# Three experts' first layers as seven half-size products a pair of feature blocks

## The edit

Two hidden blocks (a pair) of experts 1 to 3 are seen as a 2 x 2 matrix of weight blocks (two features blocks x two halves of the input) times a 2 x 2 matrix of x (two halves of the input x two halves of the chunk). The four output quarters are computed from seven products in place of eight, by the Winograd form of Strassen's scheme: three products use weights as they are, one a sum of two blocks, three sums of more; likewise for x. One product is 6 matmuls of 256 columns, so a pair takes 42 of these where it took 24 of 512 columns.

- VectorE makes the sums of x in expert 0; they are stored to DRAM, and each chunk's 7 forms are loaded from there again for each expert, one chunk ahead (`load_forms`).
- VectorE makes the sums of weights in two parts, put between its steps of a pair (`forms_in`: pairs 1 and 3 of an expert's last chunk for the next expert, pairs 1 and 2 of the first chunk for its own).
- Between the products ScalarE copies partial results out of PSUM and VectorE adds others to them (u1, c11, u2, w5, c22, c12).
- `down` of a pair comes between the products of the next pair.
- VectorE also adds the scaled y to `y_acc`, spread over the first pair and the start of the second of the next chunk; GpSimd does so for the last chunk alone.
- The probabilities are loaded a chunk at a time; the loops over experts and chunks are unrolled.

```diff
+HC = TC // 2
+YR = 2
+FORM = 4 * HC
+FORMS = 7
+XC = 2 * DB * TC
+XSPLIT = FORMS * FORM
...
@@ -423,12 +493,29 @@
             sp.wait_ge(x_split, PAIRS + NC - 1)
             sp.wait_ge(pv_done, KB * STEPS)
             sp.wait_ge(p_out, 32)
...
+            sp.dma_start(p_now[:], p_row(0)).then_inc(p_loaded, 16)
+            for piece in (FB, FB + 1):
+                piece_load(piece, piece % 2)
...
+            for piece in range(FB + 2, (E_N + 1) * FB):
+                e, f = (piece - 2) // FB, (piece - 2) % FB
+                if 1 <= e < E_N:
+                    sp.wait_ge(w_step, w_forms_of(e, f // 2) + W_FORM)
+                piece_load(piece, piece % 2)
...
-            def add_y(e, c):
-                n = NC * e + c
+            def add_last_y():
+                n = E_N * NC - 1
                 for d in range(DB):
                     gp.wait_ge(y_scaled, 4 + DB * n + d + 1)
-                    own_waits()
...
+            def next_pieces(e, scaled):
+                for p in range(FB // 2):
+                    for f in (2 * p, 2 * p + 1):
+                        up_piece(e, f)
+                    for f in (2 * p, 2 * p + 1):
+                        down_piece(e, f, scaled)
...
+            def load_p(n):
+
+                if n >= 1:
+                    act.wait_ge(y_scaled, 4 + DB * n)
+                    act.dma_start(p_now[:], p_row(n)).then_inc(p_loaded, 16)
...
+            def load_forms(use):
+
+                if use >= (E_N - 1) * NC:
+                    return
+                if use < 2:
+                    act.wait_ge(h_full, FB * (use + 2))
+                else:
+                    act.wait_ge(form_full, EVENTS * (FB // 2) * (use - 1))
+                act.wait_ge(forms_out[use % NC], 16 * 6)
+                for r in range(2):
+                    act.wait_ge(stage_out[r], 16 * (use % NC + 1))
+                split, base = (FORMS - 2) * FORM, use % 2 * XSPLIT
+                rest = form_tail[:] if use % 2 else x_all[:, split:XSPLIT]
+                act.dma_start(f32(x_all[:, base:base + split]), x_rows[use % NC, :, 0:split]).then_inc(slot_in[use % 2], 16)
+                act.dma_start(f32(rest), x_rows[use % NC, :, split:]).then_inc(slot_in[use % 2], 16)
...
+            def pair_hi(n, q, p):
+
+                even, odd = 2 * p, 2 * p + 1
+                act.wait_ge(form_full, EVENTS * q + 1)
+                act.wait_ge(g_lo_done, FB * n + even + 3)
+                act.activation(c_even[:, HC:TC], bank[:, p % 2, 0:HC], ACT.Copy).then_inc(u1_done, 1)
+                act.wait_ge(form_full, EVENTS * q + 3)
+                act.wait_ge(c12_done, 1 + q)
+                act.activation(u2, bank[:, p % 2, 0:HC], ACT.Copy).then_inc(u2_done, 1)
+                act.wait_ge(g_lo_done, FB * n + even + 4)
+                act.activation(c_odd, bank[:, 3, 0:HC], ACT.Copy).then_inc(w5_done, 1)
+                if p == 0:
+                    load_forms(n - NC + 1)
+                act.wait_ge(c22_done, q + 1)
+                act.wait_ge(g_used, FB * n + odd + 1)
+                act.activation(g_hi[:, odd % 4, HC:TC], c_odd, ACT.Relu)
+                act.wait_ge(c12_done, 1 + q + 1)
+                act.activation(g_hi[:, even % 4, :], c_even, ACT.Relu).then_inc(g_hi_done, 1)
+                act.wait_ge(form_full, EVENTS * q + 6)
+                act.activation(g_hi[:, odd % 4, 0:HC], bank[:, p % 2, 0:HC], ACT.Relu).then_inc(g_hi_done, 1)
...
+            def scale_y(n, d):
+                dve.wait_ge(g_used, 4 + FB * n + FB)
+                dve.wait_ge(p_loaded, 16 * (n + 1))
+                dve.wait_ge(y_added, min(DB * n + d + 1 + 4 - YR, DB + DB * (E_N * NC - 1)))
+                dve.tensor_tensor(y_part_of(n, d), bank[:, Y0 + d, :], p_now[:],
+                                  ALU.mult).then_inc(y_scaled, 1)
+
+            def add_y(n, d):
+                dve.wait_ge(y_zeroed, 1)
+                dve.wait_ge(y_scaled, 4 + DB * n + d + 1)
+                if n >= NC:
+                    dve.wait_ge(y_added, 4 + DB * (n - NC) + d + 1)
+                first = n % NC * TC + d * N_TOK
+                where = y_acc[:, first:first + TC]
+                dve.tensor_tensor(where, where, y_part_of(n, d), ALU.add).then_inc(y_added, 1)
...
+            def w_forms(e, p, part):
+
+                base = w_forms_of(e, p)
+                a11, a12, a21, a22 = (w_raw[r][:, k * HC:(k + 1) * HC] for r in range(2) for k in range(2))
+                s1 = [w_block(w, 2 * p + 1, 0) for w in (w_hi, w_lo)]
+                s2, s3, s4 = ([s[:, p, form, :] for s in (s_hi, s_lo)] for form in range(3))
+                a, b, d = form_a[:], form_b[:], form_c[:]
+                if part == 0:
+                    for r in range(2):
+                        dve.wait_ge(w_in_sem[r], 16 * (FB // 2) * e + 16 * (p + 1))
+                    if e == 1:
+                        dve.wait_ge(h_full, FB * (NC - 1) + 2 * p + 2)
+                        for r in range(2):
+                            dve.wait_ge(stage_out[r], 16 * NC)
+                    else:
+                        dve.wait_ge(form_full, EVENTS * (pair_of(e - 1, NC - 1, p) + 1))
+                    if base:
+                        dve.wait_ge(w_step, base)
+                    dve.tensor_tensor(a, a21, a22, ALU.add).then_inc(w_step, 1)
+                    dve.tensor_tensor(d, a11, a21, ALU.subtract).then_inc(w_step, 1)
+                    dve.wait_ge(w_step, base + 1)
+                    dve.tensor_tensor(b, a, a11, ALU.subtract).then_inc(w_step, 1)
+                    dve.tensor_copy(s1[0], a).then_inc(w_step, 1)
+                    dve.wait_ge(w_step, base + 2)
+                    dve.tensor_copy(s3[0], d).then_inc(w_step, 1)
+                    dve.wait_ge(w_step, base + 3)
+                    dve.tensor_copy(s2[0], b).then_inc(w_step, 1)
+                    dve.wait_ge(w_step, base + 4)
+                    dve.tensor_tensor(s1[1], a, f32(s1[0]), ALU.subtract).then_inc(w_step, 1)
+                else:
+                    dve.wait_ge(w_step, base + 7)
+                    dve.tensor_tensor(a, a12, b, ALU.subtract).then_inc(w_step, 1)
+                    dve.tensor_tensor(s3[1], d, f32(s3[0]), ALU.subtract).then_inc(w_step, 1)
+                    dve.tensor_tensor(s2[1], b, f32(s2[0]), ALU.subtract).then_inc(w_step, 1)
+                    dve.wait_ge(w_step, base + 8)
+                    dve.tensor_copy(s4[0], a).then_inc(w_step, 1)
+                    dve.wait_ge(w_step, base + 11)
+                    dve.tensor_tensor(s4[1], a, f32(s4[0]), ALU.subtract).then_inc(w_step, 1)
+
+            def forms_in(n, p):
+
+                e, c = n // NC, n % NC
+                if c == 0 and p in (1, 2):
+                    return e, p + 1
+                if c == NC - 1 and p in (1, 3) and e + 1 < E_N:
+                    return e + 1, p // 2
+                return None
+
+            def pair_lo(n, q, p):
+
+                even, odd = 2 * p, 2 * p + 1
+                first = p == 0
+                forms = forms_in(n, p)
+                dve.wait_ge(form_full, EVENTS * q + 2)
+                dve.wait_ge(u1_done, q + 1)
+                dve.tensor_tensor(c_even[:, 0:HC], bank[:, 2, 0:HC], c_even[:, HC:TC], ALU.add).then_inc(c11_done, 1)
+                if forms:
+                    w_forms(*forms, 0)
+                dve.wait_ge(form_full, EVENTS * q + 4)
+                dve.wait_ge(w5_done, q + 1)
+                dve.tensor_tensor(c_odd, bank[:, p % 2, 0:HC], c_odd, ALU.add).then_inc(c22_done, 1)
+                if first:
+                    scale_y(n - 1, 0)
+                if forms:
+                    w_forms(*forms, 1)
+                dve.wait_ge(form_full, EVENTS * q + 5)
+                dve.wait_ge(u2_done, q + 1)
+                dve.wait_ge(c11_done, q + 2)
+                dve.tensor_tensor(c_even[:, HC:TC], bank[:, 3, 0:HC], u2, ALU.add).then_inc(c12_done, 1)
+                if first:
+                    scale_y(n - 1, 1)
+                    add_y(n - 1, 0)
+                dve.wait_ge(g_hi_done, FB * n + even + 1)
+                dve.scalar_tensor_tensor(out=g_lo[:, even % 4, :], in0=c_even, scalar=0.0, in1=f32(g_hi[:, even % 4, :]),
+                                         op0=ALU.max, op1=ALU.subtract).then_inc(g_lo_done, 1)
+                if first:
+                    scale_y(n - 1, 2)
+                    add_y(n - 1, 1)
+                dve.wait_ge(g_hi_done, FB * n + odd + 1)
+                dve.scalar_tensor_tensor(out=g_lo[:, odd % 4, HC:TC], in0=c_odd, scalar=0.0,
+                                         in1=f32(g_hi[:, odd % 4, HC:TC]), op0=ALU.max, op1=ALU.subtract)
+                dve.scalar_tensor_tensor(out=g_lo[:, odd % 4, 0:HC], in0=bank[:, p % 2, 0:HC], scalar=0.0,
+                                         in1=f32(g_hi[:, odd % 4, 0:HC]), op0=ALU.max, op1=ALU.subtract).then_inc(g_lo_done, 1)
+                if first:
+                    scale_y(n - 1, 3)
```

(194 more changed lines are left out.)

146 lines of the change are left out of this document (91 added, 55 removed).

## The computation

```python
for e in range(4):                       # the part that the diff touches
    h = np.maximum(x @ w1[e], 0.0)       # 1536x512 @ 512x1024
    out += p[:, e:e + 1] * (h @ w2[e])   # 1536x1024 @ 1024x512
...
h = out @ w_in                           # the last layer pair
solu = h * softmax(h)
return layer_norm(solu) * g_ln @ w_out
```

## Baseline

| | |
|---|---|
| median of 3 runs | 901.85 us (901.09 to 901.96) |
| the profiled execution | 901.05 us, span 898.9 us |
| TensorE (PE) busy | 890.7 us, 99% of the span, 4440 matmuls |
| TensorE's weight loads (PEld), overlapping PE | 766.5 us, 85% |
| VectorE (DVE), ScalarE (ACT), GpSimd (POOL) busy | 377.5, 287.1, 371.1 us |
| granted TensorE clock | 9 tenths or more of full speed in all 40 slices |
| the chain that ended last | 97% of its time on PE |
| the experts' `up` matmuls, first to last issue | 231.6 to about 754 us |

### One profiled run, no edit

The page is one execution under the profiler, slowest core; times in us unless marked ns, Lnnn a source line. Parts: engine busy times, 40 slices in busy tenths (PEclk is TensorE's granted clock), DMA queues, the critical chain, the costliest instruction groups (busy, mean ns, idle before and its releaser), DMA issues.

```text
span 898.9 us, 12972 instructions
## 1 busy us (share of the span) xinstructions
PE 890.7 (99%) x4440; PEld 766.5 (85%) x4440; DVE 377.5 (42%) x735; ACT 287.1 (32%) x590; POOL 371.1 (41%) x366
## 2 busy tenths in 40 slices
PE   8999999999999999999999999999999999999998
PEld 6999999999888888888888888888888888888886
DVE  7888889889312121212021221212121212855563
ACT  6888889889311111101010101010111111322222
POOL 7378754564462057502066401167220388411110
PEclk9999999999999999999999999999999999999999
DMA  6776667752340002200012100022100022000001
GB/s 195 182 210 194 163 177 201 194 146 65 92 188 0 0 23 93 70 0 0 0 47 93 47 0 0 0 69 73 45 0 0 0 70 71 12 23 18 18 24 47
DMA packets 25163, 64.05 MB, mean 71 GB/s; under 512 B 5441, under 2 KB 7617, under 8 KB 25001
## 3 DMA queue, kind: packets, MB, share of 16 engines
q1 hardware_dynamic: 23064, 58.53, 22.6%
q10 hardware_dynamic: 2064, 5.11, 2.3%
HBM read 36.80 MB, written 3.31 MB: 45 GB/s over the span
## 4 chain that ended last, share of the span: by engine, by line
PE 97%; DVE 1%; DMA 0%; ACT 0%; issue 0%; SPq 0%; DVEq 0%
PE bank L1094 10%; PE bank L1095 10%; PE bank L1108 10%; PE bank L1096 10%; PE bank L1107 10%; PE bank L1109 10%; PE bank L1047 8%; PE bank L1024 7%; PE bank L1035 7%; PE bank L1129 2%; PE bank L1127 2%; PE bank L1161 2%; PE bank L1128 2%; PE bank L1160 2%; PE bank L1159 2%; PE bank L1008 2%
## 5 line engine op out<-in xcount | busy, mean ns | idle before, releaser
L901 DVE SCALAR_TENSOR_TENSOR g_lo<-bank,g_hi 128x512 fp32r<-128x512 f32 x96 | 66.4, 692 | 344.3 <-ACT g_hi L733 344.3
L733 ACT ACTIVATE g_hi<-bank 128x512 fp32r<-128x512 f32 x96 | 57.5, 598 | 456.9 <-PE bank L1096 456.9
L562 POOL TENSOR_TENSOR y_acc<-y_acc,y_part 128x512 f32<-128x512 f32 x48 | 60.9, 1305 | 268.7 <-DVE y_part L907 268.7
L839 DVE TENSOR_TENSOR pt_lo<-bank,pt_hi 128x384 fp32r<-128x384 f32 x192 | 97.3, 549 | 2.4 <-ACT pt_hi L666 2.4
L832 DVE TENSOR_SCALAR_CACHE_REDUCE masked<-bank 128x768 f32<-128x768 f32 x96 | 91.7, 956 | 14.2 <-PE bank L1024 7.5
L657 ACT ACTIVATE prob<-masked,row_min 128x768 f32<-128x768 f32 x96 | 90.1, 939 | 9.0 <-issue 5.3
L666 ACT ACTIVATE pt_hi<-bank 128x384 fp32r<-128x384 f32 x192 | 84.1, 491 | 26.8 <-PE bank L1035 26.8
L1035 PE MATMUL bank<-ident,prob 128*128 128x128 f32 x576 | 79.0, 272 | 0.4 <-DVE pt_lo L839 0.2
L1094 PE MATMUL bank<-x_hi,wa_hi 128*128 x192 | 74.8, 390 | 0.0
L1096 PE MATMUL bank<-x_hi,wa_lo 128*128 x192 | 74.7, 389 | 0.0
L1107 PE MATMUL bank<-g_hi,wa_hi 128*128 128x512 f32 x192 | 74.7, 389 | 0.0
(11 more groups left out here) (148 smaller groups left out, 1688.7 us busy)
## 6 DMA issues: line engine op xcount, KB each, us to landing
w_raw<-weights_in SPq DMA_DIRECT2D x40, 512.0 KB, 3.4
q_hihi<-q_hi SPq DMA_DIRECT2D x30, 192.0 KB, 4.0
k_raw<-k_t SPq DMA_DIRECT2D x8, 384.0 KB, 4.8
v_raw<-v_in SPq DMA_DIRECT2D x8, 384.0 KB, 5.0
rec_wide<-rec_rows SPq DMA_DIRECT2D x16, 192.0 KB, 3.4
p_all<-p_rows SPq DMA_DIRECT2D x1, 3072.0 KB, 10.7
out<-o_buf SPq DMA_DIRECT2D x12, 256.0 KB, 2.0
k_himask<-k_hi SPq DMA_DIRECT2D x15, 192.0 KB, 4.2
```

The costliest lines, as they stand in the source:

```text
L839: dve.tensor_tensor(pt_lo[:, m % PT, :], turned(m), f32(pt_hi[:, m % PT, :]), ALU.subtract).then_inc(pt_lo_done, 1)
```

## Timing with the edit

The edit hardly moved the run time (+0.5%).

The changed kernel takes 906.13 us (median of 5 runs, 904.10 to 907.02) against 901.39 us before: a ratio of 1.005, 95% interval 1.0036 to 1.0065. It is slower by about 4.7 us; the forecast was 893.5 us. The profiled execution (904.1 us, span 902.3 us) is the fastest of the five, 3.4 us of span above the 898.9 us of before.

The account below looks back on a forecast made before the run. TensorE was taken as the only limit: 902 us less 15 us of work saved plus 7 us of waits gave about 893.5 us, 80% range 887 to 902. Chances: faster by over 0.2% 0.79, within 0.2% 0.08, slower 0.13.

Parts of the forecast that it names:

- What bounds the kernel: Where the change acts, TensorE is the only limit, busy for all of the 75 us at the full granted clock.
- the work saved: A pair's first layer on TensorE goes from 5.44 to 5.00 us; about -15 us over 36 pairs.
- The named way to a slower kernel: Alternating weights make a 256-column matmul take 0.130 us, saving nothing; with 7 us of waits, 909 us; chance of slower 0.13.
- the term for the waits: TensorE waits for late c12 and u1: some 1 us in five chunks, 0.1 us elsewhere, 6 to 7 us in all.
- The backlog of additions and sums in the second pairs: After a chunk's turn VectorE's four scalings, four additions and, in five of nine chunks, weight sums delay c12 some 1 us.
- The transfers: Stores and loads of x run beside the work, a chunk ahead; no time was added for them.

## Review

### Why the prediction was wrong

- **What bounds the kernel, and the work saved: right.** TensorE was the limit, and a 256-column matmul keeps a pace of 0.120 us, forecast 0.119. The seven half-size products save 14.4 us of TensorE's time over 36 pairs, forecast 15. The named way to a slower kernel, alternating weights that slow the matmul to 0.130 us, did not happen: the kernel became slower by another way, one that the forecast did not name.
- **The step that failed: the term for the waits, 6 to 7 us.** The forecast let TensorE wait some 1 us in five of the nine chunks, where VectorE has additions of y and sums of weights in a row, and 0.1 us elsewhere. TensorE's gaps (the distances of its matmuls' starts less their pace) measured 17.2 us, more than the saving. The term's durations were those of VectorE working undisturbed, and it had no collision with GpSimd in it.
- **Two of the forecast's sums were loose, and neither decides:** a pair going from 5.44 to 5.00 us, 36 times, is 16 us and not 15, and five times 1 us with 31 times 0.1 us is 8 us and not 6 to 7. Together they give 894 us where 893.5 was forecast.
- **The main cause of the slowdown:** GpSimd splits weights in an expert's last chunk (the next expert's) and first chunk (the rest of its own), and VectorE's instructions whose inputs all lie in SBUF, when they come second, stand still until GpSimd's instruction is over. The remainder of relu(h) then takes 1.77 us in place of 0.69, a sum of weights 1.50 in place of 0.42, and TensorE waits behind them for partial results. With GpSimd's splits cut to 8 columns, and VectorE's work untouched, the kernel took 889.35 us in place of 906.13 and TensorE's gaps fell from 17.2 to 2.9 us. With GpSimd given extra work in the middle chunk, where it is idle and where nothing there waits for its results, the kernel took 910.35 us, and gaps of the same size arose there.
- **Why the kernel before did not suffer:** its VectorE steps in the experts (remainder, scaling) read a PSUM bank, and those keep their time beside GpSimd's work. The change put the partial results of the hidden layer into SBUF (c_all), made the sums of weights in SBUF, and moved the additions of y to VectorE: that is, it brought VectorE's work to where GpSimd gets in its way. This is read from the two traces; no run put the partial results back into PSUM.
- **The backlog of additions and sums in the second pairs: half right.** By itself it costs almost nothing: without GpSimd's splits all nine second pairs lose 0.18 us each, 1.6 us in all, the sums included, and the pair behind the sums loses none. But it is the reason why a collision reaches TensorE. With VectorE's additions of y cut to 8 columns, and all splits in place, the kernel took 891.00 us with 4.3 us of gaps: in the second pairs of the last chunks VectorE's remainder then started 0.15 us ahead of GpSimd's subtraction in place of 0.38 us behind it, so that GpSimd waited and not VectorE, and elsewhere VectorE had slack for most of what it still lost. With the sums of experts 2 and 3 cut the kernel took 896.24 us. The parts don't add up (16.8, 15.1 and 9.9 us), because a delay needs both, a full VectorE and a GpSimd that holds it up.
- **The transfers: right for x, silent on the weights.** TensorE never waited for the loads of x. In the first chunk of an expert the sums wait 1.4 to 1.6 us for weights that land late. That alone costs nothing: with the splits cut they waited 1.25 to 1.88 us at the same place, and TensorE lost nothing. Beside the collisions the loss went with it: with the additions of y cut and the collisions of the sums almost as they were, TensorE lost 0.5 us there where the wait was 0.3 to 0.4 us, and 1.6 us where it was 2.14. Why the weights land late was not tested.
- **What stays open:** the runs without a profile spread up to 907.0 us, the traced one is at 904.1, and where the others lose 2 to 3 us more was not seen. The three kernels with fewer collisions spread over 1.3 us at most, which hints at the collisions but does not show it. Additions of y given back to GpSimd, which could collide in their own way, were not tried, nor splits moved to where VectorE has slack.

The page SBUF — State Buffer of the Trainium skill, section "Who interferes with whom", says that a VectorE instruction with two SBUF inputs contends with a GpSimd instruction that reads SBUF, and that the one that comes second blocks. The trace agrees: the remainder g_lo, from two SBUF tiles, which came second, ended 0.55 us after GpSimd's subtraction, and the scaling from PSUM ran beside GpSimd's next instruction in 0.68 us, its usual time.

### What to carry to other kernels

When work moves to another engine, or a tile from PSUM to SBUF, price it at its duration beside the engines that run at that time, not alone: look in the timeline for what GpSimd does in the same microseconds, count which VectorE instructions have all inputs in SBUF, and see which of the two engines comes first. A saving on the limiting engine of 0.4 us a pair bears little waiting, so ask first whether the chain behind each product has more slack than one GpSimd instruction (here 1.3 to 1.6 us) where GpSimd works. In the trace, sum the distances of matmul starts less the pace, not the printed idle time: here 17.2 us against 10.7 us.

### What the runs showed of the hardware

A VectorE instruction whose inputs all lie in SBUF waits for GpSimd's as a whole, it is not merely slowed. For 512 elements 0.69 us became 1.77, for 256 elements 0.42 became 1.50, and a cast of 256 elements, with one input in SBUF, 0.28 us alone, took 1.38. They ended 0.55, 0.27 and 0.16 us after GpSimd's instruction, each its own length less about 0.14 us. It goes the other way round as well: where the remainder came first, 0.15 us ahead, it kept 0.68 us, and GpSimd's subtraction took 1.69 us in place of the 1.29 that it takes undisturbed. One input in PSUM is enough to be free of it: after the change all 36 scalings of experts 1 to 3 took 0.68 to 0.69 us, and before the change VectorE's remainder kept 0.69 us in the midst of four GpSimd additions (537.74 to 542.80), as the timelines of the kernel before show:

```profile
537.74 5.06 POOL L562 TENSOR_TENSOR y_acc<-y_acc,y_part 128x512 f32<-128x512 f32 x4 [33.43 <-DVE y_part L907]
...
539.91 0.69 DVE L901 SCALAR_TENSOR_TENSOR g_lo<-bank,g_hi 128x512 fp32r<-128x512 f32 x1 [0.56 <-ACT g_hi L733]
```

A 512-column float32r matmul keeps a pace of 0.227 us and a 256-column one 0.120, so two halves cost 0.013 us more than the whole. Over a pair that takes 0.28 of the 0.68 us that an eighth less work (24 x 0.227 / 8) would have saved; 0.40 us are left.
